# Retention loads of k and v moved from SyncE's queue to GpSimd's, with five buffers each

### Which function is being tuned?

```python
# 1. retention: q, k, v are (4, 8, 768, 64); gamma_h = 1 - 2**(-5-h)
for t in range(768):
    state = gamma * state + einsum('bhd,bhe->bhde', k[:, :, t], v[:, :, t])
    y[:, :, t] = einsum('bhd,bhde->bhe', q[:, :, t], state) / sqrt(64)
x = y.transpose(0, 2, 1, 3).reshape(3072, 512)
# 2. soft mixture: 8 experts, 4 slots each; w1 (8, 512, 1024), w2 (8, 1024, 512)
logits = x @ phi                                # (3072, 32)
slot_input = softmax(logits, over rows).T @ x   # (32, 512)
slot_out[e] = relu(slot_input[e] @ w1[e]) @ w2[e]
x = softmax(logits, over slots) @ slot_out
# 3. routed mixture, one expert for a row, by cosine with emb
out[row] = gate[row] * (relu(x[row] @ w1b[e]) @ w2b[e])
```

### What was edited?

k and v have five buffers each instead of three. Two further buffers of k and two of v are laid into slot 7 of W, the last w1 slot (`LATE`). They are used for chunks below 20 (`SHORT`); from chunk 20 on the buffers rotate by three, so that slot 7 is free for the last expert's w1. The first three k loads and the first v load stay on SyncE's queue, with semaphores of their own. All others (21 of k, 23 of v) are issued by GpSimd, after the scaling of a chunk, up to six chunks of k and four of v ahead. SyncE keeps q and the w1 quarters: seven quarters to five chunks instead of three to two, and the last four, into slot 7, in the last two chunks behind waits for the buffers there. Unused semaphores are removed and two loop variables renamed.

```diff
+BUFS, SHORT, LATE = 5, 20, 7
+FIRST_K, FIRST_V = 3, 1
+
+
+def buffer_of(n):
+
+    return n % BUFS if n < SHORT else (n - SHORT) % 3
+
+
+def uses(n, first):
+
+    return sum(buffer_of(m) == buffer_of(n) for m in range(first, n + 1))
...
-        v_raw.append(in_w(DM))
+        v_raw.insert(0, in_w(DM))
         am = in_w(H * P).rearrange("p (h t) -> p h t", h=H)
         kT = in_w(DM).rearrange("p (j t) -> p j t", j=PAIR)
         qT.append(in_w(2 * DM).rearrange("p (j t) -> p j t", j=PAIR))
         xT = [in_w(DM).rearrange("p (j t) -> p j t", j=KD) for _ in range(2)]
+        k_raw += [W[:, LATE * SLOT + n * DM:LATE * SLOT + (n + 1) * DM] for n in range(2)]
+        v_raw += [W[:, LATE * SLOT + n * DM:LATE * SLOT + (n + 1) * DM] for n in range(2, 4)]
         qs_first = [qs, am.rearrange("p h t -> p (h t)")[:, 0:DM]]
...
-        q_in, k_in, v_in = ([sem(f"{t}_in{n}") for n in range(3)] for t in "qkv")
+        q_in = [sem(f"q_in{n}") for n in range(2)]
+        k_in, v_in = ([sem(f"{t}_in{n}") for n in range(BUFS)] for t in "kv")
+        k_first, v_first = ([sem(f"{t}_first{n}") for n in range(FIRST_K if t == "k" else FIRST_V)] for t in "kv")
...
-            def load_k(n):
-                sp.wait_ge(ks_ready, n + 1)
-                sp.dma_start(k_raw[n % 3].rearrange("p (h d) -> p h d", h=H),
-                             k[n // CH, :, n % CH * P:(n % CH + 1) * P, :].rearrange("h p d -> p h d")).then_inc(k_in[n % 3], 16)
-
-            def load_v(n):
-                sp.wait_ge(y_ready, n + 1)
-                sp.dma_start(v_raw[n % 3].rearrange("p (h d) -> p h d", h=H),
-                             v[n // CH, :, n % CH * P:(n % CH + 1) * P, :].rearrange("h p d -> p h d")).then_inc(v_in[n % 3], 16)
+            def first_k(n):
+                sp.dma_start(k_raw[n].rearrange("p (h d) -> p h d", h=H),
+                             k[0, :, n * P:(n + 1) * P, :].rearrange("h p d -> p h d")).then_inc(k_first[n], 16)
+
+            def first_v(n):
+                sp.dma_start(v_raw[n].rearrange("p (h d) -> p h d", h=H),
+                             v[0, :, n * P:(n + 1) * P, :].rearrange("h p d -> p h d")).then_inc(v_first[n], 16)
...
+            def asked(n):
+
+                return min(max(n - 2, 0) * 7 // 5, LATE * QUARTERS) if n < NT - 2 else LATE * QUARTERS + (n - (NT - 2)) * 2
+
             load_two_q(0)
-            load_k(0)
+            first_k(0)
             sp.dma_start(cst[:, EARLY:CONSTS], consts[:, EARLY:CONSTS]).then_inc(all_consts_in, 16)
-            for n in range(NT):
-                if n + 1 < NT:
-                    load_k(n + 1)
-                if n == 0:
-                    load_two_q(1)
-                elif n % 2 and n + 3 < NT:
+            first_k(1)
+            load_two_q(1)
+            first_v(0)
+            first_k(2)
+            for n in range(1, NT):
+                if n % 2 and n + 3 < NT:
                     load_two_q((n + 3) // 2)
-                load_v(n)
-                for m in range(max(n - 2, 0) * 3 // 2, max(n - 1, 0) * 3 // 2):
-                    if m < FIRST * QUARTERS:
-                        first_quarter(m)
+                sp.wait_ge(y_ready, n + 1)
+                for m in range(asked(n), asked(n + 1)):
+                    if m == LATE * QUARTERS:
+                        sp.wait_ge(ks_ready, SHORT + 3)
+                        sp.wait_ge(y_ready, SHORT + 3)
+                    first_quarter(m)
...
             def scale_k(n):
                 c = n % CH
-                pool.wait_ge(k_in[n % 3], 16 * (n // 3 + 1))
+                if n < FIRST_K:
+                    pool.wait_ge(k_first[n], 16)
+                else:
+                    pool.wait_ge(k_in[buffer_of(n)], 16 * uses(n, FIRST_K))
                 fac = const("kf")[:, c * H:(c + 1) * H].unsqueeze(2).broadcast_to([P, H, D])
                 nc.gpsimd.tensor_tensor(ks[n % 2].rearrange("p (h d) -> p h d", h=H),
-                                        k_raw[n % 3].rearrange("p (h d) -> p h d", h=H), fac, ALU.mult
+                                        k_raw[buffer_of(n)].rearrange("p (h d) -> p h d", h=H), fac, ALU.mult
                                         ).then_inc(ks_ready, 1)
 
+            def before(n):
+
+                return n - BUFS if n < SHORT + 3 else n - 3
+
+            def load_k(n):
+                if n >= BUFS:
+                    pool.wait_ge(ks_ready, before(n) + 4)
+                pool.dma_start(k_raw[buffer_of(n)].rearrange("p (h d) -> p h d", h=H),
+                               k[n // CH, :, n % CH * P:(n % CH + 1) * P, :].rearrange("h p d -> p h d")
+                               ).then_inc(k_in[buffer_of(n)], 16)
+
+            def load_v(n):
+                if n >= BUFS:
+                    pool.wait_ge(y_ready, before(n) + 4)
+                pool.dma_start(v_raw[buffer_of(n)].rearrange("p (h d) -> p h d", h=H),
+                               v[n // CH, :, n % CH * P:(n % CH + 1) * P, :].rearrange("h p d -> p h d")
+                               ).then_inc(v_in[buffer_of(n)], 16)
+
+            def k_asked(n):
+
+                return min(4 + (3 * n + 1) // 2, n + 6, NT - 1 if n < NT - 4 else NT)
+
+            def v_asked(n):
+
+                return min(2 + 2 * n, n + 4, NT - 1 if n < NT - 2 else NT)
+
             scale_k(0)
+            load_v(1)
             scale_k(1)
+            load_k(3)
             for n in range(NT - 2):
                 c = n % CH
                 if c < CH - 1:
                     pool.wait_ge(update_ready, n - n // CH + 1)
                 pool.wait_ge(scores_ready, n + 1)
                 scale_k(n + 2)
+                for m in range(v_asked(n), v_asked(n + 1)):
+                    load_v(m)
+                for m in range(k_asked(n), k_asked(n + 1)):
+                    load_k(m)
...
-                vt = v_raw[n % 3]
+                vt = v_raw[buffer_of(n)]
...
-                pe.wait_ge(v_in[n % 3], 16 * (n // 3 + 1))
+                if n < FIRST_V:
+                    pe.wait_ge(v_first[n], 16)
+                else:
+                    pe.wait_ge(v_in[buffer_of(n)], 16 * uses(n, FIRST_V))
```

More of the change, by code:

```diff
@@ L222, in retention_two_mixtures @@
         logits_ready, logits_copied = sem("logits_ready"), sem("logits_copied")
-        attention_done = sem("attention_done")
         w_in = [sem(f"w_in{n}") for n in range(WS)]
-        w_used = sem("w_used")
-        dve_step, act_step = sem("dve_step"), sem("act_step")
+        dve_step = sem("dve_step")
         emb_sq, emb_root, emb_ready, embT_ready, embT_copied = (
@@ L685, in load_rows @@
             def load_rows(i):
-                for v in range(WT):
+                for w in range(WT):
                     nc.gpsimd.indirect_dma_start(
-                        out=srt[v], out_offset=None, in_=token_rows,
-                        in_offset=bass.IndirectOffsetOnAxis(ap=token[:, WT * i + v:WT * i + v + 1], axis=0)).then_inc(srt_in[v], 16)
+                        out=srt[w], out_offset=None, in_=token_rows,
+                        in_offset=bass.IndirectOffsetOnAxis(ap=token[:, WT * i + w:WT * i + w + 1], axis=0)).then_inc(srt_in[w], 16)
             def scatter(i, v):
@@ L735, in _ @@
             pool.wait_ge(gate_out, 16)
-            for v in range(WT):
-                load_gates(0, v)
+            for w in range(WT):
+                load_gates(0, w)
             for i in range(2, 4):
```

### What does the profiler show before the change?

The page is one execution under the profiler, slowest core; times in us unless marked ns, Lnnn a source line. Parts: engine busy times, 40 slices in busy tenths (PEclk is TensorE's granted clock), DMA queues, the critical chain, the costliest instruction groups (busy, mean ns, idle before and its releaser), DMA issues.

```text
span 366.7 us, 8946 instructions
## 1 busy us (share of the span) xinstructions
PE 334.3 (91%) x3536; PEld 250.6 (68%) x3537; DVE 140.7 (38%) x257; ACT 136.4 (37%) x243; POOL 105.7 (29%) x111
## 2 busy tenths in 40 slices
PE   7699999999999997999853999999999999999990
PEld 4588778787877874333141377888888888888870
DVE  2475565554455534604039982220222022201200
ACT  6255445455444533012011655442344224432310
POOL 4221121122112210001120365543644364533221
PEclk9899999999999999899965899999999999999996
DMA  8999999999999999899667501211211121111010
GB/s 210 243 289 263 286 293 297 297 273 257 279 289 287 269 342 377 289 389 386 226 174 266 206 22 57 72 59 45 72 44 57 43 72 43 57 46 59 30 63 31
DMA packets 81966, 67.46 MB, mean 184 GB/s; under 512 B 52648, under 2 KB 65144, under 8 KB 81920
## 3 DMA queue, kind: packets, MB, share of 16 engines
q1 hardware_dynamic: 77808, 57.27, 53.3%
q0 software_dynamic: 4096, 9.53, 7.8%
q10 hardware_dynamic: 16, 0.02, 0.0%
HBM read 58.93 MB, written 7.88 MB: 182 GB/s over the span
## 4 chain that ended last, share of the span: by engine, by line
PE 69%; DMA 10%; DVE 7%; SPq 7%; POOL 2%; issue 2%; ACT 0%; POOLq 0%; DVEq 0%
PE ps L1457 33%; PE psAB L1215 5%; PE psAB L1241 5%; PE psAB L1304 4%; DMA W<-in_k_dram 4%; DMA W<-in_moe_w_dram 3%; PE psAB L1448 3%; PE ps L1233 3%; PE ps L1147 3%; PE psAB L1248 2%; PE ps L1159 2%; SPq L308 2%; DMA W<-in_q_dram 2%; PE ps L1172 2%; SPq L352 2%
## 5 line engine op out<-in xcount | busy, mean ns | idle before, releaser
L1035 DVE SCALAR_TENSOR_TENSOR h_low<-psAB,h_high 128x1024 fp32r<-128x1024 f32 x24 | 28.3, 1220 | 98.5 <-ACT h_high L571 98.5
L660 POOL TENSOR_TENSOR W<-W,cst 128x512 f32<-128x512 f32 x24 | 25.7, 1071 | 100.2 <-DMA W<-in_k_dram 65.7
L583 ACT ACTIVATE yout<-ps,gates 128x512 f32<-128x512 f32 x24 | 16.5, 689 | 88.1 <-PE ps L1457 86.8
L1457 PE MATMUL ps<-w_high,h_high 128*128 x176 | 44.7, 396 | 0.0
L1457 PE MATMUL ps<-w_low,h_high 128*128 x176 | 43.6, 390 | 0.0
L1457 PE MATMUL ps<-w_high,h_low 128*128 x176 | 43.5, 389 | 0.0
L694 POOL DMA_INDIRECT out_dram<-yout,target x24 | 24.2, 1010 | 62.5 <-ACT yout L583 61.8
L815 DVE TENSOR_TENSOR W<-psAB,cst 128x1024 f32<-128x1024 f32 x24 | 29.4, 1224 | 25.5 <-PE psAB L1215 25.5
L1457 PEld LDWEIGHTS ps<-w_low,h_high 128*128 128x128 f32 x176 | 33.0, 188 | 7.1
L1457 PEld LDWEIGHTS ps<-w_high,h_low 128*128 128x128 f32 x176 | 33.0, 188 | 6.9
L1457 PEld LDWEIGHTS ps<-w_high,h_high 128*128 128x128 f32 x176 | 32.2, 188 | 6.6 <-issue 0.3
(11 more groups left out here) (238 smaller groups left out, 457.6 us busy)
## 6 DMA issues: line engine op xcount, KB each, us to landing
W<-in_moe_w_dram SPq DMA_DIRECT2D x36, 512.0 KB, 6.7
W<-in_moe_w_dram SPq DMA_DIRECT2D x7, 2048.0 KB, 10.4
W<-in_q_dram SPq DMA_DIRECT2D x12, 512.0 KB, 6.2
W<-in_k_dram SPq DMA_DIRECT2D x24, 256.0 KB, 5.7
W<-in_v_dram SPq DMA_DIRECT2D x24, 256.0 KB, 7.0
W<-in_moe_w_dram SPq DMA_DIRECT2D x2, 1024.0 KB, 6.1
w_raw<-in_moe_w_dram SPq DMA_DIRECT2D x4, 512.0 KB, 9.1
token_rows<-rows POOLq DMA_DIRECT2D x4, 384.0 KB, 4.7
```

Of the source, the lines that this page charges most:

```text
L660: nc.gpsimd.tensor_tensor(ks[n % 2].rearrange("p (h d) -> p h d", h=H), k_raw[n % 3].rearrange("p (h d) -> p h d", h=H), fac, ALU.mult).th ...
L1035: V.scalar_tensor_tensor(h_low[u][:, part_of], psAB[:, part_of], 0.0, h_high[u][:, part_of].bitcast(fp32), ALU.max, ALU.subtract).then_inc ...
L1457: return mm(z, of_tile(h, v)[:, j, :], w[:, ds(at + j * DM, DM)], **flags)
```

### How fast was the old version?

| | |
|---|---|
| time, median of 3 runs | 369.3 us (368.51, 369.3, 374.74) |
| span of the profiled execution | 366.7 us |
| busy: PE, PEld, DVE, ACT, POOL | 334.3, 250.6, 140.7, 136.4, 105.7 us |
| DMA queue q1 (hardware) | 77808 packets, 57.27 MB |
| DMA queue q0 (software) | 4096 packets, 9.53 MB |
| moved up to 180 us | 53.49 MB, mean 297 GB/s |
| k loads | 24 of 256 KB, 5.7 us from issue to landing |
| v loads | 24 of 256 KB, 7.0 us |
| q loads | 12 of 512 KB, 6.2 us |
| w1 quarters and w2 quarters | 36 of 512 KB, 6.7 us |

### What was predicted before the run?

The prediction took TensorE to set the pace in retention while the DMA engines are full. 369.3 - 1.9 us of k waits = 367.4 us, with a little left to contention: 367.7 us, range 363.5 to 373.

### Did it help?

Run time went up by 1.3%.

The changed kernel takes 373.36 us (median of 4 runs, 372.18 to 375.9) against 369.43 us (4 runs, 368.51 to 374.74): ratio 1.0131, 95% interval 1.0087 to 1.0176. It is slower by 1.3%, where 0.5% faster was forecast. The spans of the two profiled executions are 370.7 and 366.7 us.

What follows compares the result with a forecast made beforehand.

Steps and rivals of the forecast that it cites:

- the waits for k that reach TensorE: Retention, middle seven chunks: of GpSimd's 65.7 us wait for k, only 7 x 0.27 = 1.9 us reaches TensorE.
- a queue of their own and five buffers: Retention: k and v loads behind their own queue, five buffers deep, should remove the middle chunks' 1.9 us excess.
- an issue on GpSimd: Retention: 47 added issues, estimated 1.1 us per 1,024 rows; with scaling about 3.3 us in a 5.3 us chunk.
- what the end of retention gains passes on one for one: Behind retention: w2 loads start when retention frees their slots, so an earlier end passes on about one for one.
- 0.3 us is enough for contention: Whole kernel: a little of the gain left to contention, making the sum of 367.4 a forecast of 367.7 us.
- the sum of 367.4: Whole kernel: 369.3 us before minus the 1.9 us gain gives 367.4 us.
- The way to the other side: Each chunk grows 0.3 us from dearer packets, crowded k and v, or slow issues: about 376 us; slower by over 2% 0.07.

### Why was the prediction wrong?

The forecast was 367.7 us; the changed kernel takes 373.4 us, 1.3% more than before (369.4).

The main cause: TensorE ran out of instructions. Its program is fetched in packets of 16 KB over the same DMA engines as the data, about one every 7 us in retention. With k and v on GpSimd's queue, issued up to six chunks ahead, beside the w1 quarters on SyncE's, these fetches come later in the program, by 5.3 and 5.0 us at the second and sixth, and TensorE stood still for 0.56, 1.89, 1.31 and 1.46 us inside groups of matmuls that wait for nothing, 5.2 us in all. Each pause stands where one fetched block of the program ends and the next begins, some 252 matmuls and weight loads apart, and ends 1.3 to 1.7 us after a fetch does. The granted clock fell to 0.60 behind the longest pause, which cost another 1.5 us. Chunks 1 to 11 took 61.8 us instead of 53.2.

Step by step:

- That the waits for k that reach TensorE are worth 1.9 us in the middle chunks: right. Those seven chunks went from 38.96 to 37.12 us.
- That a queue of their own and five buffers take these waits away: the gain came, but not by that. With the w1 quarters spread thinner and nothing else changed, three buffers and one queue, the same seven chunks took 37.02 us. The spreading, which the forecast didn't price, is enough, so that this part of the sum came out is partly luck.
- That an issue on GpSimd takes about 1.1 us and fits into a chunk: right; 0.89 to 0.91 us, and it costs TensorE nothing.
- That what the end of retention gains passes on one for one: right, with the other sign. 4.14 us later at the last scores, 4.0 us in the span.
- That 0.3 us is enough for contention, the difference between the sum of 367.4 and the forecast of 367.7 us: this step failed. Chunks 1 to 11 took 8.6 us more. The sum listed the data that TensorE waits for and left out its instructions, which share the DMA engines. In the kernel before this was at zero cost in one trace and 0.8 us in another, so no row of the page showed it as a price; only the queue of instruction packets in the DMA table was there to ask about.
- The way to the other side was seen as dearer packets or crowded loads that make each chunk longer by 0.3 us, 376 us in all. The size was of the right order (3.9 us were lost, not 6.7), the form wrong: from chunk 12 on no chunk is longer, and the loss comes in four jumps within 45 us.

What holds this up. With the same five buffers and the same spreading but every k and v load on SyncE's queue the kernel took 367.7 and 368.3 us (ratios 0.9976 and 0.9973) with no such pause in two traces; there k was issued up to four chunks ahead instead of six. With v alone on GpSimd's queue and k up to five chunks ahead on SyncE's it took 367.6 us (0.9993) and had one pause of 0.63 us, so loading far ahead isn't enough for the loss. With k and v both on GpSimd's queue but only about three and two chunks ahead it took 368.2 us (1.0025, 0.9982 to 1.0068, against 1.0087 to 1.0176), with two pauses, 2.5 us in all. So it takes both, k and v on the second queue and loading far ahead on it, to lose 1.3%. With no w1 quarter beside them in the first twelve chunks, k and v on GpSimd's queue made no pause up to 95 us either, and chunk 11 came at 67.9 instead of 76.5 us; there the DMA engines had slack too (share 0.74). Over twelve versions the time of chunks 1 to 11 rises with the sum of the pauses, with small inversions, from 53.1 us at none to 61.8 at 5.2. In a stream of matmuls without any wait, the same loads at the same 248 GB/s made a fetch late by 2.1 us on average from one queue and by 3.7 us from two.

What fell: the late load of v for chunk 2 is a cost of 0.7 us, not the cause, since with it mended the kernel still took 372.9 us. The burst of loads at the start may be a part: filling the buffers slowly took the early pauses away and gave 371.4 us, a ratio of 1.0074 (1.0029 to 1.012) that isn't clear of the changed kernel's. The early v, the slow filling and w1 quarters begun three chunks later, all together, still took 372.4 us; its trace has a pause of 1.73 us near 60 us with the lower clock behind it.

What stays open. It was not shown why a second queue makes a fetch later. The form of the packets counts: GpSimd's queue moved the 11.5 MB of k and v in 3,520 packets, 3.3 KB each, where SyncE's took rows of 256 bytes, and a fetch beside k and v alone was late by up to 1.4 us on SyncE's queue and up to 4.7 us on GpSimd's, but by only 2.0 to 2.8 us beside large rows on either. The Trainium skill says in "DMA: Bandwidth & Descriptors", section "Queues, rings and completion order", that an engine goes round its queues by whole packets, and that a packet there holds some 9 to 17 descriptors. That large packets delay a fetch agrees with it. The packets that the profile lists take 0.17 to 0.28 us each in the traces (medians of those of 4,096 bytes on either queue); if each of them were one descriptor, one of the page's packets would take 1.5 to 4.8 us, an estimate from the page's count, and one turn could explain a delay of 4 us. No run shows whether it is so. The streams without waits showed the lateness and no pause, so the last step, from a late fetch to a stop, rests on retention's own traces; by an estimate from them a fetch may be 4.0 us late in retention and 5.4 us in the faster of two such streams (32 matmuls and weight loads a us against 38), where the latest was 4.7. And chance has a share: the kernel before had a pause of 0.84 us in one of two traces, and with only its quarters spread one of 2.06 us in one of two.

No version was shown to beat the kernel before. Its quarters spread, nothing else, gave 0.9959 (0.9914 to 1.0005) and 0.9965 (0.9931 to 1.0).

### What carries over to other kernels?

An engine that is busy all the time and runs a long unrolled program has a supply of its own to lose: ask of each change in the loads what else travels on the DMA engines. An "issue" gap inside a group of equal matmuls that ends 1.3 to 1.7 us after the end of a 16 KB instruction packet, and stands at the same few places of the program from trace to trace, is a late fetch and not a wait of the program. When the DMA engines are full and the loads have slack, keep them on one hardware queue, and take a second queue only for an amount that leaves the fetches alone: v alone on GpSimd's cost nothing that could be measured (0.9993), k and v together up to six chunks ahead 1.3%, and about three chunks ahead 0.25% (0.9982 to 1.0068). Uneven loads are worth a look before further buffers: spreading the w1 quarters alone took the waits of the middle chunks away.

### What did the runs show of the hardware?

- Instruction fetches of TensorE: one packet of 16 KB for 256 matmul and weight-load records in the streams, mostly 0.9 to 1.4 us on its engine. Late by at most 0.5 us without loads, 2.1 us on average beside 247 GB/s from SyncE's queue, 3.7 us beside 249 GB/s from both.
- TensorE went on 1.3 to 1.7 us after the end of the packet that it had waited for, in 28 pauses. A fetch starts at the earliest at about the moment when TensorE passes the end of a block (0.1 us after it in two traces) and must be there at the end of the next, so about one block is held ahead.
- Behind pauses of 1.89 and 1.73 us the granted clock was 0.60 and 0.57 over the next 4 us, 3.4 us of it at the lower of its two levels, 1.2 GHz, and 1.00 again after that; the same 3.4 us came behind 1.81 us (v of chunks 1 and 2 on SyncE's queue) and 2.00 us (slow fill). But the length of the pause doesn't decide it: behind 2.06 us (quarters spread), 2.08 us (quarters later) and 2.36 us (changed kernel, second trace) the clock stayed at 1.00, as behind the pauses under 1.7 us.
- An issue of 256 KB in rows of 256 bytes takes GpSimd 0.89 to 0.91 us. The same loads issued by ScalarE held up its copies, and the kernel took 386.5 us.
- VectorE's scaling of q rose from 914 to 1,094 ns with the change. It was no effect of GpSimd's issues: with all loads on SyncE's queue it was 1,057 ns, and with nothing but the quarters spread 1,185 and 1,104 ns, so it goes with the spreading.
